# The tail ordered by batch pair, its low-rank steps moved into the units, and the feed-forward loop written out

**Profiler page.** One profiled execution on the slowest core, in us unless ns is written; L12 is line 12 of the kernel. 1 busy time (PEld: TensorE's weight loads), 2 busy tenths in 40 slices (PEclk: granted clock), 3 DMA queues, 4 the chain that ended last, 5 costly groups with the idle time before them and its releaser, 6 DMA issues.

```text
span 2765.2 us, 37106 instructions
## 1 busy us (share of the span) xinstructions
PE 2736.5 (99%) x14519; PEld 2646.0 (96%) x14519; DVE 2141.5 (77%) x2473; ACT 1036.0 (37%) x1392; POOL 195.4 (7%) x228
## 2 busy tenths in 40 slices
PE   8999999999999999999999999999999999999999
PEld 7999999999999999999999999999999989999999
DVE  6888887888788788888887987886767865666665
ACT  6543333333333333333333333333322433344333
POOL 0111001001011011010010010100100000000000
PEclk9999999999999999999999999999999999999999
DMA  6868668677677586686686776766862000000000
GB/s 211 201 162 207 165 192 189 158 195 181 168 188 179 169 206 158 189 192 147 195 193 166 191 163 178 194 166 181 203 137 69 24 3 29 30 28 30 28 30 35
DMA packets 102349, 396.09 MB, mean 143 GB/s; under 512 B 10656, under 2 KB 28736, under 8 KB 102080
## 3 DMA queue, kind: packets, MB, share of 16 engines
q0 software_dynamic: 31680, 143.29, 29.6%
q1 hardware_dynamic: 70528, 250.83, 25.8%
HBM read 355.15 MB, written 38.93 MB: 143 GB/s over the span
## 4 chain that ended last, share of the span: by engine, by line
PE 97%; DVE 2%; issue 1%; ACT 0%; DMA 0%; DVEq 0%; SPq 0%; ACTq 0%
PE bank L1249 24%; PE bank L1250 24%; PE bank L1248 24%; PE bank L1340 2%; PE bank L1343 2%; PE bank L1344 2%; PE bank L1342 2%; PE bank L1341 2%; PE bank L1192 2%; PE bank L1328 2%; PE bank L1325 2%; PE bank L1327 2%; PE bank L1329 2%; PE bank L1326 1%; PE bank L1288 1%; PE bank L1290 1%
## 5 line engine op out<-in xcount | busy, mean ns | idle before, releaser
L1248 PE MATMUL bank<-w_h,z_op 128*128 128x424 f32 (+1 forms) x3465 | 1235.2, 356 | 6.6 <-DVE z_op L908 2.7
L1249 PE MATMUL bank<-w_l,z_op 128*128 128x424 f32 (+1 forms) x3465 | 1231.4, 355 | 0.0
L1250 PE MATMUL bank<-w_h,z_op 128*128 128x424 f32 (+1 forms) x3465 | 1230.6, 355 | 0.0
L576 ACT ACTIVATE w_h<-w_raw 128x1272 fp32r<-128x1272 f32 x385 | 487.3, 1266 | 1083.1 <-PE bank L1250 980.5
L1248 PEld LDWEIGHTS bank<-w_h,z_op 128*128 128x128 f32 x3465 | 652.4, 188 | 25.2 <-DVE z_op L908 3.0
L1249 PEld LDWEIGHTS bank<-w_l,z_op 128*128 128x128 f32 x3465 | 652.2, 188 | 16.6
L1250 PEld LDWEIGHTS bank<-w_h,z_op 128*128 128x128 f32 x3465 | 652.2, 188 | 15.6
L919 DVE TENSOR_TENSOR w_l<-w_raw,w_h 128x1272 fp32r<-128x1272 f32 x385 | 569.7, 1480 | 60.9 <-ACT w_h L576 60.9
L552 POOL DMA_DIRECT2D w_raw<-in_w_tok x220 | 192.9, 934 | 1876.3 <-DVE w_l L919 1321.0
L1127 DVE SCALAR_TENSOR_TENSOR hid_l<-bank,hid_h 128x384 fp32r<-128x384 f32 x264 | 144.4, 557 | 149.2 <-ACT hid_h L791 146.6
L955 DVE TENSOR_TENSOR Y<-Y,bank 128x1272 f32<-128x1272 f32 (+1 forms) x105 | 154.8, 1474 | 112.7 <-PE bank L1250 112.2
(11 more groups left out here) (127 smaller groups left out, 2961.7 us busy)
## 6 DMA issues: line engine op xcount, KB each, us to landing
w_raw<-in_w_tok SPq DMA_DIRECT2D x220, 636.0 KB, 4.3
w_raw<-in_w_tok POOLq DMA_DIRECT2D x220, 636.0 KB, 6.4
z_raw<-z_out SPq DMA_DIRECT2D x85, 576.0 KB, 6.5
z_out<-zf SPq DMA_DIRECT2D x65, 384.0 KB, 6.3
x_win<-in_xin SPq DMA_DIRECT2D x22, 585.0 KB, 6.5
out<-res SPq DMA_DIRECT2D x22, 576.0 KB, 2.8
v_raw<-in_v SPq DMA_DIRECT2D x11, 144.0 KB, 2.6
w_raw<-in_w SPq DMA_DIRECT2D x1, 1536.0 KB, 6.5
```

The source lines that it names most:

```text
L576: nc.scalar.activation(w_h[:, s % WRING], w_raw[:, SLOT[s]], ACT.Copy).then_inc(wh_ready, 1)
L1248: mm(to, zh, wh, start=(k == 0 and not goes_on), stop=False, skip_group_check=goes_on)
L1249: mm(to, zh, wl, start=False, stop=False, skip_group_check=goes_on)
L1250: last = mm(to, zl, wh, start=False, stop=(k == KC - 1), skip_group_check=goes_on)
```

**Old kernel.**

| | before |
|---|---|
| time, median of 3 (lowest to highest) | 2765.6 us (2765.45 to 2766.06) |
| the profiled execution | 2767.24 us, its span 2765.2 us |
| TensorE busy | 2736.5 us, 99% |
| VectorE busy | 2141.5 us, 77% |
| ScalarE busy | 1036.0 us, 37% |
| chain that ended last | TensorE 97%, VectorE 2%, issue 1% |
| mean granted clock | 0.996 |

**Reference program.**

```python
# x: (4, 4224, 192); out = _moe2_ref(_moe_ref(_attn_ref(x)))
def _attn_ref(x, weight):           # causal 7-tap convolution, softmaxed taps for each of 8 heads
    ...
def _moe_ref(x, w_theta, w_tok_r, w_tok_i, w_ch):
    theta = x @ w_theta
    zr, zi = x * cos(theta), x * sin(theta)
    yr = np.einsum('ts,bsd->btd', w_tok_r, zr)      # 4224 x 4224 token mixing, twice
    yi = np.einsum('ts,bsd->btd', w_tok_i, zi)
    u = x + yr + yi
    return u + np.maximum(u @ w_ch, 0.0)
def _moe2_ref(x, U, V, w_ch1, w_ch2):
    xt = x.transpose(0, 2, 1)
    h = xt @ U @ V                                  # U: 4224 x 32, V: 32 x 4224
    u = x + h.transpose(0, 2, 1)
    ch = np.maximum(u @ w_ch1, 0.0) @ w_ch2         # 192 -> 768 -> 192
    return u + ch
```

**Modification.** The tail takes the eleven groups of pair 0 first and then those of pair 1, instead of both pairs of a group in turn. Pair 0's low-rank steps (copy, spread, split, multiply with V, add, split of the sum) stand at the beginnings of units 14 to 22 of the tail; pair 1's copy, spread and split stand in the first feed-forward unit. Some buffers are placed elsewhere (`half_s` is two tensors, `g_parts` holds one pair). The loops over the feed-forward groups are written out on TensorE, VectorE, ScalarE and SyncE. Helper functions that were only moved, with `half_s[p]` in the place of `half_s[:, p]`, are left out below.

```diff
--- before.py
+++ after.py
@@ -241,8 +241,14 @@
             pieces += 1 + half
     SUMS_BEFORE.append(SUMS_BEFORE[-1] + pieces)
 
-TAIL = [(g, p) for g in (6, 7, 8, 9, 10, 0, 1, 2, 3, 4, 5) for p in (1, 0)]
+
+
+TAIL = [(g, p) for p in range(PAIRS) for g in (6, 7, 8, 9, 10, 0, 1, 2, 3, 4, 5)]
 TU = len(TAIL)
+OF_PAIR = TU // PAIRS
+
+
+G_BANK = (6, 3)
 
 
 def ring_use(f, last):
@@ -305,6 +311,9 @@
             ch_raw = sb(first, "ch_raw", [P, len(BLOCKS), P])
         with ExitStack() as first:
             u_raw = sb(first, "u_raw", [P, TOK_TILES, RANK])
+        with ExitStack() as first:
+            half_0 = sb(first, "half_0", [P, 2, GW], F32R)
+            g_parts = sb(first, "g_parts", [2 * RANK, GW])
         w2_raw = sb(early, "w2_raw", [P, FT, D])
         ch_h = sb(early, "ch_h", [P, len(BLOCKS), P], F32R)
         ch_l = sb(early, "ch_l", [P, len(BLOCKS), P], F32R)
@@ -327,15 +336,16 @@
             vt_h = sb(tail, "vt_h", [P, 2, TP, GW], F32R)
             vt_l = sb(tail, "vt_l", [P, 2, TP, GW], F32R)
             w1_raw = sb(tail, "w1_raw", [P, 4, FF])
-        full_h = sb(late, "full_h", [P, 2, 2, GW], F32R)
-        full_l = sb(late, "full_l", [P, 2, 2, GW], F32R)
-        half_s = sb(late, "half_s", [P, 2, 2, GW], F32R)
-        g_s = sb(late, "g_s", [3 * RANK, PAIRS * GW], F32R)
-        g_parts = sb(late, "g_parts", [2 * RANK, PAIRS * GW])
+        half_1 = sb(late, "half_1", [P, 2, GW], F32R)
         moved = sb(late, "moved", [P, GW])
         hid_h = sb(late, "hid_h", [P, 4, GW], F32R)
         hid_l = sb(late, "hid_l", [P, 4, GW], F32R)
         res = sb(late, "res", [P, 2, TP, GW])
+        fill_2 = sb(late, "fill_2", [P, 2688])
+        full_h = sb(late, "full_h", [P, 2, 2, GW], F32R)
+        full_l = sb(late, "full_l", [P, 2, 2, GW], F32R)
+        g_s = sb(late, "g_s", [3 * RANK, PAIRS * GW], F32R)
+        half_s = (half_0, half_1)
         late.close()
         early.close()
 
@@ -533,7 +543,7 @@
                     sp.wait_ge(res_ready, at(i, 8, 4 * p + 4))
                     sp.dma_start(out[i, p], res[:, p]).then_inc(stored[p], 16)
 
-            with sp.Fori(0, GROUPS - 1) as i:
+            for i in range(GROUPS - 1):
                 stores(i, False)
             stores(GROUPS - 1, True)
             for p in range(PAIRS):
@@ -702,7 +712,7 @@
 
             def copy_u(t):
                 g, p = TAIL[t]
-                act.wait_ge(recombined, 4 if t < 2 else 2 * TG)
+                act.wait_ge(recombined, (4, 6)[t] if t < 2 else 2 * TG)
                 act.wait_ge(wl_ready, NS)
                 if t >= 2:
                     act.wait_ge(acc_free, done)
...
@@ -736,9 +746,49 @@
                     b = 1 if n == 7 else 3
                     nc.scalar.activation(w1_h[:, b], w1_raw[:, b], ACT.Copy).then_inc(late_hi, 1)
 
...
+            def u2_half_hi(i, p, odd, cols):
+
+                rows = slice(64 * odd, 64 * odd + 64)
+                nc.scalar.activation(half_s[p][rows, odd], Y[rows, TP * p + 1, cols], ACT.Copy).then_inc(u2_hi, 1)
+
+            def copy_g(p):
+                act.wait_ge(g_done, OF_PAIR * (p + 1))
+                if p:
+                    act.wait_ge(g_summed, p)
+                nc.scalar.activation(g_parts[:], bank[6 + p][0:2 * RANK, 0:GW], ACT.Copy).then_inc(g_copied, 1)
+
+            def split_g(p):
+                act.wait_ge(g_summed, p + 1)
+                nc.scalar.activation(g_s[:, p * GW:(p + 1) * GW], bank[G_BANK[p]][0:3 * RANK, 0:GW],
+                                     ACT.Copy).then_inc(gs_h, 1)
+
             copy_u(0)
             copy_u(1)
             for t in range(TU + 1):
+                if t == 14:
+                    v_hi(0, 0)
+                    act.wait_ge(late_lo, 3)
+                    copy_g(0)
+                if t == 15:
+                    split_g(0)
+                if t == 20:
+                    act.wait_ge(hid_free, 4)
+                    u2_whole_hi(0, TP, 0, slice(0, GW))
+                if t == 21:
+                    u2_half_hi(0, 0, 0, slice(0, GW))
+                    u2_half_hi(0, 0, 1, slice(0, GW))
                 if t >= 1:
                     copy_vt(t - 1)
                 if t + 2 < TU:
@@ -747,37 +797,7 @@
                     late_copy(t - 3)
 
 
...
-            v_hi(0, 0)
-            act.wait_ge(g_done, TU)
-            for p in range(PAIRS):
-                nc.scalar.activation(g_parts[:, p * GW:(p + 1) * GW], bank[6 + p][0:2 * RANK, 0:GW],
-                                     ACT.Copy).then_inc(g_copied, 1)
-            for p in range(PAIRS):
-                act.wait_ge(g_summed, p + 1)
-                nc.scalar.activation(g_s[:, p * GW:(p + 1) * GW], bank[3 + p][0:3 * RANK, 0:GW],
-                                     ACT.Copy).then_inc(gs_h, 1)
-            u2_whole_hi(0, TP, 0, slice(0, GW))
-            u2_half_hi(0, 0, 0, slice(0, GW))
-            u2_half_hi(0, 0, 1, slice(0, GW))
-
...
+            def unit_act(i, p, last, first=False):
                 def move(odd):
 
                     src, dst = (slice(64, P), slice(0, 64)) if not odd else (slice(0, 64), slice(64, P))
@@ -790,6 +810,8 @@
                     act.wait_ge(hid_free, at(i, 2 * HID, HID * p + f + 1))
                     nc.scalar.activation(hid_h[:, f % 4], bank[ring_use(f, last) % 3][:, 0:GW],
                                          ACT.Relu).then_inc(relu_hi, 1)
+                    if first and f == 3:
+                        split_g(1)
                     if f == 7:
                         move(0)
                     if f == 8 and not last:
@@ -799,8 +821,9 @@
                             u2_half_hi(i, 1 - p, odd, nxt)
                 move(1)
 
-            with act.Fori(0, GROUPS - 1) as i:
-                unit_act(i, 0, False)
+            copy_g(1)
+            for i in range(GROUPS - 1):
+                unit_act(i, 0, False, first=(i == 0))
                 v_hi(i, 1)
                 unit_act(i, 1, False)
             unit_act(GROUPS - 1, 0, False)
@@ -1050,11 +1073,51 @@
                 vec.tensor_tensor(w1_l[rows, b], w1_raw[rows, b], w1_h[rows, b].bitcast(F32),
                                   ALU.subtract).then_inc(hid_free, 1)
 
...
+            def g_lo(p):
+                dve.wait_ge(gs_h, p + 1)
+                lo = g_s[RANK:2 * RANK, p * GW:(p + 1) * GW]
+                vec.tensor_tensor(lo, bank[G_BANK[p]][RANK:2 * RANK, 0:GW], lo.bitcast(F32),
+                                  ALU.subtract).then_inc(gs_l, 1)
+
             dve.wait_ge(recombined, 2 * TG)
             split_u(0)
             evacuate(NS - 1)
             split_u(1)
             for t in range(TU + 1):
+                if t == 15:
+                    v_lo(0, 0)
+                if t == 16:
+                    g_lo(0)
+                if t in (17, 18, 19):
+                    add_low_rank(0, 0, 0, t - 17, 6, slice(0, GW))
+                if t == 21:
+                    u2_whole_lo(0, 0, 0, slice(0, GW))
+                if t == 22:
+                    u2_half_lo(0, 0, 0, 0, slice(0, GW))
+                    u2_half_lo(0, 0, 0, 1, slice(0, GW))
                 if t < TU:
                     g, p = TAIL[t]
                     for o in range(TP):
@@ -1083,44 +1146,6 @@
                 if t == 14:
                     w1_lo(3)
 
-
...
-            v_lo(0, 0)
-            dve.wait_ge(mix_added, TP * TU)
-            for p in range(PAIRS):
-                dve.wait_ge(gs_h, p + 1)
-                cols = slice(p * GW, (p + 1) * GW)
-                g_lo = g_s[RANK:2 * RANK, cols]
-                vec.tensor_tensor(g_lo, bank[3 + p][RANK:2 * RANK, 0:GW], g_lo.bitcast(F32),
-                                  ALU.subtract).then_inc(gs_l, 1)
-            for t in range(TP):
-                add_low_rank(0, 0, 0, t, t, slice(0, GW))
-            u2_whole_lo(0, 0, 0, slice(0, GW))
-            u2_half_lo(0, 0, 0, 0, slice(0, GW))
-            u2_half_lo(0, 0, 0, 1, slice(0, GW))
-
             def unit_dve(i, p, last, first=False):
                 def relu_lo(f):
                     dve.wait_ge(relu_hi, at(i, 2 * HID, HID * p + f + 1))
@@ -1152,6 +1177,8 @@
                     if FT <= f < FT + TP and not last:
                         add_low_rank(i, p + 1, 1 - p, f - FT, (ring_use(f, last) - 1) % 3, nxt)
                     relu_lo(f)
+                    if first and p == 0 and f == 3:
+                        g_lo(1)
                     if f == FT + 1:
                         finish_whole(0)
                     if f == FT + 2:
@@ -1167,7 +1194,7 @@
             unit_dve(0, 0, False, first=True)
             v_lo(0, 1)
             unit_dve(0, 1, False, first=True)
-            with dve.Fori(1, GROUPS - 1) as i:
+            for i in range(1, GROUPS - 1):
                 unit_dve(i, 0, False)
                 v_lo(i, 1)
                 unit_dve(i, 1, False)
@@ -1270,9 +1297,18 @@
                     pe.wait_ge(vt_lo, KC * t + r + 1)
                     o = bank[6 + p][0:2 * RANK, 0:GW]
```

(95 more changed lines are left out.)

**Forecast.** TensorE, busy for 99% of the span, was taken to bound the kernel. The terms 7.8 + 2.3 + 1.0 = 11.1 us, about 0.4%, took 2765.6 to 2754.4 us, range 2751.5 to 2758.0.

**Effect.** About level: a run takes 0.37% less time than it did.

| | before | after |
|---|---|---|
| median (lowest to highest), 6 runs each | 2765.52 us (2764.99 to 2766.58) | 2755.24 us (2754.49 to 2755.78) |
| ratio, 95% interval | | 0.9963 (0.995 to 0.9975) |
| the profiled execution | 2767.24 us, span 2765.2 | 2755.78 us, span 2754.0 |
| mean granted clock | 0.996 | 0.999 |

A forecast was written before the change was run, and what follows sets the result against it.

The forecast's parts named there:

- 7.8 us of idling go: Between last gather and first up-projection: 9.6 us pause, less TensorE's two spread products (1.3) and three low-rank matmuls (0.5).
- 2.3 us of low clock go: First three up-projections after the pause: 15 matmuls took 4.97 us against 15 x 0.177; 2.3 us of low clock goes.
- VectorE absorbs the moved steps, and the last gather's short waits stay: Tail: moved steps add VectorE and ScalarE 0.5 to 1.5 us in a few units, absorbed; last gather's waits for VectorE stay.
- 1.0 us from writing the loops out: Feed-forward units splitting V: TensorE waits 0.42 us per looped group, 0.31 in the written-out first; nine times 0.11 saved.
- the strongest case for the other side: Longer instruction streams stall engines 2 us in each of nine groups, handover still gains 10: 2773 us; slower given 0.04.

**Why the prediction was right, and where its terms were off.**

The prediction said 2754.4 us, from 2751.5 to 2758.0 (2765.6 less its 11.1 is 2754.5); measured were 2755.24 us. **The main cause is the one it named: the chain of copies, splits and sums between the tail's last gather and the first up-projection no longer stands between them.** TensorE went from the last gather to the first up-projection in 0.17 us where it had taken 9.80, and the low clock after the pause is gone. With these steps moved and the loops left as they were, the kernel took 2756.1 us, 9.2 below the kernel before, of 10.3 in all.

- **7.8 us of idling go.** Right in kind, too large by 0.7. The prediction took the pause of 9.6 us less 1.8 us for TensorE's own work in it. The stretch lost 9.63 us, but that work cost 2.57 where it runs now: 1.60 in the tail (1.0 for one spread product, 0.6 for three low-rank matmuls) and 0.97 in the first feed-forward unit, which took 22.59 us, against 21.62 in the kernel before with its pause filled by 42 unused matmuls. A spread product was taken at 0.65 us. In the filled pause, at full clock, two back to back took 1.45 from the first one's start to the next matmul's; one alone takes 0.82 and lengthens the steps on either side of it by 0.2 together, where a split-operand matmul of as many columns takes 0.18. The Trainium skill says in "FP8 and Floating Point Precision", TensorE Precision Notes, that a true FP32 matmul makes four passes through the array. The trace goes that way: the spread is a plain f32 matmul, and its 0.82 us are 4.6 times the 0.176 of its neighbours. No run separates the passes from the change of form around it.
- **2.3 us of low clock go.** Right: with the 42 matmuls put into the pause the granted clock stayed at 1.00, and the first unit took 21.62 us and not 24.17, 2.55 us less.
- **VectorE absorbs the moved steps, and the last gather's short waits stay.** Right. The tail grew by hardly more than TensorE's own moved matmuls, the waits of 0.6 us in the last gather stayed, and there was room to spare: four more VectorE instructions (1.92 us) ahead of each of two tail units did not lengthen any.
- **1.0 us from writing the loops out.** Right in size, place and engine. The second unit of each group also splits V; with VectorE's loop alone put back these units went from 22.25 to 22.36 us, with TensorE's alone they stayed. Written out in the kernel before, the loops shortened the feed-forward units by 0.93 us.
- **Not foreseen, 0.4 us:** the new places of the buffers. Alone in the kernel before they took ten of the units from 21.78 to 21.72 us, 0.44 us in all.
- **Not foreseen, some 1 us the other way:** the sum was read from one profiled execution. The same instructions between last gather and first up-projection took 9.80 and 9.89 us in two profiled executions (2767.24 and 2767.0 us, the longest of their kernels) and 8.72 us in two others (2763.9 and 2764.9 us, near the medians of theirs), by when the clock fell. So the median of before had about 1.1 us less to give here than its profile. The token mixing was longer in the same two, 2138.0 and 2137.8 us against 2136.8 and 2136.9; with four profiles, whether the two go together stays open.

In the spans the sum is 9.63 + 2.55 - 2.57 for the handover, 1.0 for the loops and 0.4 for the places, 11.0 us; the rest to 11.2 lies ahead of the tail, at the end and in rounding. The medians differ by 10.3. The prediction had each mechanism, but that its 11.1 meets the spans so closely is partly luck: the moved work was priced some 0.8 too low, which the low clock (0.25 more) and the places (0.4) nearly made good. The engines did not stall on the longer instruction streams, as the strongest case for the other side had it: every written-out unit was as short as its looped twin or shorter.

What the change left on the table: in each group V's copy and split stood ahead of the first split of the hidden layer. Put behind the fourth up step, they gave 5.1 us more by the medians (2750.12 us), 4.6 of it in these units: nearly half as much as the whole change, for two moved steps.

**What to carry to other kernels.**

Where two stages meet on the engine that bounds the kernel, look at what the last unit of the one must finish for the first unit of the other, and order the units so that this is one part of the data and not all of it. A pause there costs twice, by its length (9.6 us here, of which 2.6 came back as work elsewhere) and by the clock after it (2.55 us); price moved work by its cost at its new place, and read a term that depends on the clock from more than one profile. Then look at the beginnings of the repeated units: a small step that is needed late but stands first in an engine's queue cost 0.5 us in each of ten units.

**What the runs showed of the hardware that was not expected.**

- The clock fell 1.5 us after the last gather in one execution and 4 us after it in another with the same instructions around it, which made the pause 9.8 or 8.7 us long. In two further profiles it fell 1.4 and 4.4 us after it. The Trainium skill says in "TensorE: Matmul & The Clock Gate", Part 1, that the number of slow matmuls at a kernel's start varies from run to run. Here, in the middle of a kernel, it was the moment at which the clock fell that varied.
- The pitch of the feed-forward matmuls (the time from one start to the next) depends on where their operands lie: units of 123 matmuls took 21.78 us with the old places and 21.72 with the new, and only the places and two waits of ScalarE differed. Which operand does it was not tried.
- The looped VectorE started the first sum of a unit 0.31 us behind TensorE's first matmul, the written-out one 0.20 us behind it. TensorE's loop cost nothing: with it alone put back the units took 21.71 to 21.72 and 22.25 to 22.26 us, as written out.
